# Picking columns in four groups of 16 lanes, and storing tiles in pairs, in a one-core attention and expert kernel

**Profile.** How to read it: one execution, slowest core, us unless ns; L and a number is a source line. 1 busy time by engine, 2 the same in 40 slices (tenths; PEclk the granted TensorE clock), 3 DMA queues, 4 the chain that set the end, 5 groups by cost and what they waited for, 6 DMA issues and landing times.

```text
span 212.9 us, 6686 instructions
## 1 busy us (share of the span) xinstructions
PE 197.8 (93%) x2592; PEld 146.5 (69%) x2593; DVE 153.5 (72%) x379; ACT 62.9 (30%) x145; POOL 85.8 (40%) x163
## 2 busy tenths in 40 slices
PE   6899999999999999999999999998999979999970
PEld 6887677888888888788877774434455755548770
DVE  2869999879779887988798643785470561769880
ACT  0311223133222222232232452132130382653510
POOL 2179946645545444565330210468530001121330
PEclk9999999999999999999999999999999996999998
DMA  5999999898886979699959999999400294002795
GB/s 132 267 250 242 281 247 321 233 273 229 279 273 186 304 208 273 165 310 280 310 153 398 419 375 439 414 432 430 187 3 0 93 347 154 2 0 74 248 369 207
DMA packets 22914, 52.18 MB, mean 245 GB/s; under 512 B 4832, under 2 KB 14560, under 8 KB 21856
## 3 DMA queue, kind: packets, MB, share of 16 engines
q1 hardware_dynamic: 19424, 46.48, 65.7%
q10 hardware_dynamic: 3456, 5.25, 8.8%
HBM read 46.99 MB, written 4.72 MB: 243 GB/s over the span
## 4 chain that ended last, share of the span: by engine, by line
PE 76%; DVE 9%; issue 4%; SPq 3%; DMA 3%; ACT 2%; DVEq 0%; ACTq 0%
PE ps L1452 11%; PE ps L1394 9%; PE ps L1475 6%; PE ps L1414 6%; PE ps L1603 5%; PE ps L1622 5%; PE ps L1483 4%; PE ps L1464 4%; PE ps L1428 3%; DMA raw<-rT 3%; PE ps L1684 2%; PE ps L1493 2%; SPq L478 2%; PE ps L1540 2%; PE ps L1794 2%
## 5 line engine op out<-in xcount | busy, mean ns | idle before, releaser
L640 POOL TENSOR_TENSOR kt<-raw,dec_k 128x512 f32<-128x512 f32 x23 | 36.5, 1585 | 37.7 <-PE ps L1394 25.6
L839 DVE TENSOR_TENSOR at<-ps,mask 128x1024 f32<-128x1024 f32 x24 | 29.2, 1216 | 1.4 <-PE ps L1394 1.4
L1157 ACT ACTIVATE xt<-ps 128x384 f32<-128x384 f32 x24 | 11.7, 490 | 61.2 <-PE ps L1483 43.3
L1394 PE MATMUL ps<-rt,kt 48*128 48x128 f32 x384 | 27.9, 285 | 0.9 <-DVE kt L858 0.6
L632 POOL TENSOR_TENSOR ks<-kn,dec_n 128x384 f32<-128x384 f32 x20 | 22.3, 1117 | 12.6 <-PE ps L1464 11.9
L1394 PEld LDWEIGHTS ps<-rt,kt 48*128 48x128 f32 x384 | 23.3, 187 | 5.0 <-issue 3.6
L1452 PE MATMUL ps<-at,vn 128*64 128x128 f32 x384 | 26.3, 279 | 0.0
L1452 PEld LDWEIGHTS ps<-at,vn 128*64 128x64 f32 x384 | 20.5, 136 | 4.7 <-issue 4.5
L820 DVE TENSOR_TENSOR rt<-raw,dec_r 128x512 f32<-128x512 f32 x24 | 18.2, 757 | 1.7 <-DMA raw<-rT 1.5
L1150 ACT ACTIVATE yt<-ps 128x512 f32<-128x512 f32 x24 | 14.3, 598 | 15.2 <-PE ps L1452 15.1
L842 DVE TENSOR_TENSOR rk<-raw 128x512 f32<-128x512 f32 x24 | 17.7, 739 | 0.3 <-PE ps L1428 0.3
(11 more groups left out here) (264 smaller groups left out, 338.7 us busy)
## 6 DMA issues: line engine op xcount, KB each, us to landing
w_first<-w1a SPq DMA_DIRECT2D x8, 768.0 KB, 6.0
w_first<-w2a SPq DMA_DIRECT2D x8, 768.0 KB, 6.5
a_slot<-w1a SPq DMA_DIRECT2D x4, 1536.0 KB, 14.7
x_slot<-w2a SPq DMA_DIRECT2D x3, 1536.0 KB, 13.2
out<-x SPq DMA_DIRECT2D x24, 192.0 KB, 2.3
kn<-k_nat SPq DMA_DIRECT2D x20, 192.0 KB, 5.2
vn<-v_nat SPq DMA_DIRECT2D x20, 192.0 KB, 5.7
raw<-kT ACTq DMA_DIRECT2D x20, 96.0 KB, 3.2
```

What stands on the lines that cost most here:

```text
L640: pool.tensor_tensor(kt[b % 2][:], k_raw[b], dec_k[:], ALU.mult).then_inc(kt_ready, 1)
L839: dve.tensor_tensor(at[i][:], scores.rearrange("p (h c) -> p h c", c=C), bcast(mask[:], 1, H), ALU.mult).then_inc(at_ready, 1)
L1394: last = pe.matmul(scores[:, (h * PAIRS + q) * C:(h * PAIRS + q + 1) * C], kt[i][rows, q, :], rt[i][rows, q, :], start=True, stop=True, sk ...
```

**Starting point.**

| quantity | value |
|---|---|
| median of 3 executions | 214.56 us (212.89 to 214.61) |
| profiled execution: its time, its span | 214.61 us, 212.9 us |
| granted TensorE clock, mean | 0.988 |
| TensorE busy | 197.8 us (93%) |
| VectorE busy | 153.5 us (72%) |
| ScalarE, GpSimd busy | 62.9 us (30%), 85.8 us (40%) |
| stores of the output | 24, of 192 KB each, median 2.3 us from issue to landing |

**Task.**

```python
def _moe2_ref(x, w_skip, w_gate, w1, w2):   # 8 experts, F = 1024
    do_compute = x @ w_skip > 0
    xc = x[do_compute]
    logits = xc @ w_gate
    e_idx = np.argmax(logits, axis=1)
    ...  # gate_w: the softmax probability of the chosen expert
    for e in range(E):
        mask = e_idx == e
        if not mask.any():
            continue
        h = np.maximum(xc[mask] @ w1[e], 0.0)
        y[mask] = gate_w[mask, None] * (h @ w2[e])
    out[do_compute] = xc + y
```

**Modification.** The picks of one round are no longer 64 lanes in two column groups but 16 for the lower and 16 for the upper four tiles of columns, in four column groups of 32, whose results together fill 128 partitions; the copy and the product that regrouped the picked rows are gone. The limit of picks per round is now 16 lanes for each residue of the column number and half. The work of the expert is placed elsewhere among the first outputs, on three engines; the count of routed tokens stands in the last stage; stores take two tiles each, but for the last two.

```diff
-    PICKS = HALF
-    ITEMS = F // PICKS
+    LANES = P // REP // 2
+    ITEMS = F // REP // LANES
-    SIDES = P // PICKS
+    SIDES = 2
-    U_COUNT = 12
+    U_G, U_ROWS, U_PICK = (7, 9, 11), 13, 18
+    COUNTED = 3
+    STORES = TILES // 2 + 1
...
-            return bank[(4, 6, 5, 7)[g % HB]]
+            return bank[(4, 7, 5, 6)[g % HB]]
...   # SyncE
                 for k in range(KD):
                     sp.dma_start(w1e[:, k], w1b_e[k]).then_inc(w1e_in[k], 16)
+                sp.wait_ge(w1e_in[0], fixed(ne * 16 + 16))
...
-            for u in range(TILES):
-                sp.wait_ge(*((y_pool, evacuated[u][1]) if by_pool(u) else evacuated[u]))
-                store(u, 1)
+            for u in range(0, TILES, 2):
+                for w in (u, u + 1):
+                    sp.wait_ge(*((y_pool, evacuated[w][1]) if by_pool(w) else evacuated[w]))
+                    if u == TILES - 2:
+                        store(w, 1)
+                if u < TILES - 2:
+                    store(u, 2)
...   # VectorE
             route(0)
             take_x2(by_vector[0])
-            dve.wait_ge(count_done, 1)
-            dve.tensor_reduce(near[:], by_expert(0), AX, ALU.max).then_inc(near2_ready, 1)
             route(1)
             take_x2(by_vector[1])
-            dve.wait_ge(count_done, 2)
-            dve.tensor_reduce(near2[:], by_expert(1), AX, ALU.max).then_inc(near2_ready, 1)
...
-                dve.tensor_reduce(row_count[:], mixed[:], AX, ALU.add).then_inc(row_ready, 1)
-                found_next(dve.tensor_tensor(in_row[:], bcast(mixed[:], 1, FT), before_in_row[:], ALU.mult), at + 4)
-                found_next(dve.tensor_reduce(in_row_sum[:], in_row[:], AX, ALU.add), at + 5)
                 dve.wait_ge(off_done, ne + 1)
-                found_next(dve.tensor_tensor(rank1[:], off_ps, in_row_sum[:], ALU.add), at + 6)
+                found_next(dve.scalar_tensor_tensor(out=rank1[:], in0=mixed[:], scalar=0.5, in1=off_ps, op0=ALU.mult, op1=ALU.add), at + 3)
...
             find_mixed(0)
             pick_next(0)
-            take_x2(by_vector[2])
+            most_mixed(0)
+            dve.wait_ge(gate_sum, 4)
+            dve.reciprocal(rs1[:], rs1[:]).then_inc(gate_sum, 1)
             take_g_part(0)
             pick_over(0)
-            dve.wait_ge(gate_sum, 4)
-            dve.reciprocal(rs1[:], rs1[:]).then_inc(gate_sum, 1)
-            count_items(0, 0.0)
+            take_x2(by_vector[2])
             low_of_g(0)
             take_x2(by_vector[3])
-            take_w_part(0)
             low_of_h(0, 0)
+            low_of_w(0)
             low_of_m(0)
-            low_of_w(0)
             low_of_h(1, 0)
...   # in the last stage, behind a group's additions
+                if g == COUNTED:
+                    take_count()
+                    count_items(0, 0.0)
...   # ScalarE
-            copies_of_x2(0, U_COUNT)
+            copies_of_x2(0, U_G[1])
             act.wait_ge(route_shift, 2)
             act.activation(ra[:], ra[:], ACT.Exp).then_inc(route_exp, 1)
-            copies_of_x2(U_COUNT, 14)
-            rows_of_g(0)
-            copies_of_x2(14, 18)
-            linear_part(0)
-            copies_of_x2(18, 22)
+            copies_of_x2(U_G[1], U_G[2])
             act.wait_ge(first_known, 1)
             e_first = load_first_expert(act)
+            rows_of_g(0)
+            copies_of_x2(U_G[2], U_PICK)
             high_of_g(0)
-            copies_of_x2(22, TILES)
-            act.wait_ge(room_set, 1)
+            linear_part(0)
+            copies_of_x2(U_PICK, 20)
             high_of_h(0, 0)
+            high_of_w(0)
+            copies_of_x2(20, TILES)
             high_of_m(0)
             gates_of(e_first)
-            high_of_w(0)
...   # TensorE: all eight tiles of columns in four column groups
+            def picked_w(n, half):
+
+                for o in range(half * REP, (half + 1) * REP):
+                    j = o % REP
+                    last = pe.matmul(wx_ps[SLOTS * j:SLOTS * (j + 1)], pick[:, o, :], wx[:, o, :], start=(half == 0), stop=(half == 1),
                                      skip_group_check=True)
...
-            def picked_rows(n):
-
-                pe.wait_ge(w_part_ready, n + 1)
-                pe.matmul(wx_ps, same_side[:].rearrange("p r s -> p (r s)"), w_part[:], start=True, stop=True).then_inc(wx_done, 1)
...
-            count(0)
-            first_outputs(U_EARLY, U_COUNT)
-            pe.wait_ge(near2_ready, 1)
-            count(1)
-            first_outputs(U_COUNT, 15)
-            product_g(0)
-            first_outputs(15, 17)
+            first_outputs(U_EARLY, U_G[0])
+            for k in range(KD):
+                product_g(0, [k])
+                if k < KD - 1:
+                    first_outputs(U_G[k], U_G[k + 1])
+            first_outputs(U_G[KD - 1], U_ROWS)
             columns_of_g(0)
-            first_outputs(17, 18)
+            first_outputs(U_ROWS, 15)
             offsets(0)
+            first_outputs(15, U_PICK)
+            picked_g(0, 0)
+            pe.wait_ge(wx_in[0], 16)
+            picked_w(0, 0)
+            columns_of_picked(0)
             linear_part(0)
-            first_outputs(18, 22)
-            picked_g(0, 0)
-            picked_w(0, range(FH))
-            first_outputs(22, TILES)
-            columns_of_picked(0)
-            picked_w(0, range(FH, FT))
+            first_outputs(U_PICK, 20)
             pe.wait_ge(g4_ready, 1)
             hidden(0, 0)
+            picked_w(0, 1)
             linear_rows(0)
-            picked_rows(0)
             hidden(1, 0)
+            first_outputs(20, TILES)
             pe.wait_ge(m4_ready, 1)
             hidden(2, 0)
...
                 second(g, 0, first_free)
                 if g + 3 < GROUPS:
                     hidden(g + 3, 0)
+                if g == COUNTED - 1:
+                    count()
```

More of the change, by code:

```diff
@@ L46, in build @@
     HB = 4
-    FOUND = 9
-    PICKS = HALF
-    ITEMS = F // PICKS
+    FOUND = 7
+    LANES = P // REP // 2
+    ITEMS = F // REP // LANES
     FJ = F // REP
     GW = SLOTS + 1
-    SIDES = P // PICKS
+    SIDES = 2
     AHEAD_RAW = NRAW - 1
@@ L56, in build @@
     U_EARLY, RL_EARLY, RL_EVERY = 5, 10, 3
+    U_G, U_ROWS, U_PICK = (7, 9, 11), 13, 18
+    COUNTED = 3
     RT = TILES // 2
-    assert C == P and B == GE == REP == P // SLOTS and HALVES == 2 and FT == 2 * REP and SIDES == 2
+    STORES = TILES // 2 + 1
+    assert C == P and B == GE == REP == P // SLOTS and HALVES == 2 and FT == 2 * REP and LANES * SIDES == SLOTS
     spot = [(nc.sbuf_base + 31) // 32 * 32]
@@ L198, in build @@
     routed = sb("routed", [P, TILES, E])
-    near, near2 = sb("near", [1, E]), sb("near2", [1, E])
+    near = sb("near", [1, E])
     exp_any = sb("exp_any", [1, E])
@@ L245, in build @@
     lin = sb("lin", [P, FT, SLOTS])
-    pick = sb("pick", [P, FT, PICKS])
+    pick = sb("pick", [P, FT, SLOTS])
     wx_hi, wx_lo = sb("wx_hi", [P, DM], F32R), sb("wx_lo", [P, DM], F32R)
     m_hi, m4 = sb("m_hi", [P, DM], F32R), sb("m4", [P, DM], F32R)
-    m_part, w_part = sb("m_part", [P, DM]), sb("w_part", [P, DM])
+    m_part = sb("m_part", [P, DM])
     g_row, g_sq = sb("g_row", [P, FJ]), sb("g_sq", [P, FJ])
@@ L252, in build @@
     g_hi, g4 = sb("g_hi", [P, P], F32R), sb("g4", [P, P], F32R)
-    order = sb("order", [P, PICKS])
+    order = sb("order", [P, SIDES, LANES])
     steps_of = sb("steps_of", [1, ITEMS - 1])
[L255 to L258, removed]
+    positive, g_sum, g_mean2, mixed, rank1 = (
+        sb(n, [P, FT]) for n in ("positive", "g_sum", "g_mean2", "mixed", "rank1"))
     most = sb("most", [1, 1])
@@ L333, in build @@
         found = sem("found")
-        pick_ready, g_part_done, g_part_ready, w_part_done, w_part_ready, gx_done, g_hi_ready, g4_ready = (
-            sem("pick_ready"), sem("g_part_done"), sem("g_part_ready"), sem("w_part_done"), sem("w_part_ready"),
-            sem("gx_done"), sem("g_hi_ready"), sem("g4_ready"))
+        pick_ready, g_part_done, g_part_ready, gx_done, g_hi_ready, g4_ready = (
+            sem("pick_ready"), sem("g_part_done"), sem("g_part_ready"), sem("gx_done"), sem("g_hi_ready"),
+            sem("g4_ready"))
         wx_done, wx_hi_ready, wx_lo_ready = sem("wx_done"), sem("wx_hi_ready"), sem("wx_lo_ready")
@@ L392, in build @@
         sums_ps, off_ps = bank[4][:, SMALL:SMALL + FT], bank[4][:, SMALL + FT:SMALL + 2 * FT]
-        total_ps = bank[4][0:1, SMALL + 2 * FT:SMALL + 2 * FT + 1]
+        total_ps = bank[4][0:1, SMALL + 2 * FT:SMALL + 2 * FT + REP]
+        count_ps = bank[5][0:1, 0:TILES * E]
         norms_ps = bank[5][:, NF - FT:NF]
@@ L397, in build @@
         g_part_ps = bank[7][:, FJ:FJ + GW]
-        w_part_ps, wx_ps = bank[6][:, 0:DM], bank[7][:, 0:DM]
+        wx_ps = bank[6][:, 0:DM]
         gx_ps = bank[7][:, 0:P]
@@ L575, in _, with load_expert @@
             sp.dma_start(w2_of[GE + 3].rearrange("p t d -> p (t d)"), w2v[GE + 3]).then_inc(w2_in[3], 16)
-            def load_expert(e):
```

(124 more changed lines are left out.)

14 lines of the change are left out of this document (4 added, 10 removed).

**Predicted.** Between the router and the last stage TensorE was taken to set the pace, with short waits for VectorE; at the end, store transfers bind. 214.56 - 2.2 + 2.2 + 0.2 gave about 214.8 us, range 212.7 to 216.4.

**After the run.** Slower: a run takes 1.1% more time than it did.

The kernel after took 217.38 us (median of 12 executions, 214.68 to 219.62), the kernel before 216.49 us in its 12 (212.89 to 222.97). The ratio after to before is 1.011, with a 95% interval of 1.006 to 1.017: slower by 1.1%, about 2.4 us. All ratios here leave out the slow executions of each kernel, those more than 1.5% above its fastest, so they are not the ratios of the medians. Predicted were 214.8 us against 214.56, a ratio of 1.001. A part of the scatter lies ahead of the change: the attention's last masked scores begin at 117.9 us in the profile before, at 120.6 us in that after, and at 117.0 to 120.0 us in the others, with the same code.

A forecast was written before the change was run, and what follows sets the result against it.

The forecast's parts named there:

- What goes away: Between router and last stage: picked rows cost about 1.4 us less, regrouping and a wait go; first combine product 2 to 2.5 us earlier.
- What the copies cost: VectorE's copies of tiles 13, 19 and 22 wait behind later products; g4 to m4 grows from 3.1 to about 5.3 us.
- The step that failed: Ahead of the last stage: the gain of about 2.2 us is spent on the longer way from g4 to m4.
- within half a microsecond: The last stage, which waits for m4, starts no more than half a microsecond from where it did before.
- The tail: Stores at 366 GB/s from 204 on bind; pairing brings nothing; VectorE's count and table add 1.2 us, all but 0.2 hidden.
- The other side: TensorE reaches outputs 13, 19, 22 early, VectorE never held; last stage 2 us earlier, 212.7 us; faster by over 1%: 0.20.

**Why the prediction was nearly right in its mechanism and wrong in its size.**

**The main cause.** The change really shortens TensorE's work before the last stage (it was busy for 20.8 us up to `m4` before, and for 16.8 us with the change and the copies moved), but the copies of tiles 13, 19 and 22 to `x2` stand in VectorE's program ahead of steps on which TensorE waits, while the outputs that they copy are now issued late. With tile 13's copy alone put behind the search for mixed columns the kernel was back at 0.997 of before (0.992 to 1.002). With all three put later (and ScalarE's high part of m moved ahead of its own last copies) it took 209.68 us, 0.972 of before, instead of 1.011, and `m4`, which the last stage waits for, came 5.9 us earlier. Against a profile of the kernel after in which two added products kept the clock up, the order was worth 4.6 us; the rest is TensorE's lower clock. No run puts the late copies into the kernel before, so how much of the gain over it needs the change is not shown.

**What goes away.** The prediction said that four column groups halve the time of the picked rows, that the regrouping product and the wait for the second count go, and that the first combine product comes 2 to 2.5 us earlier. In the profile of the kernel after it came 2.0 us earlier (18.56 us behind the router product's release, 20.58 before). In the second profile of the same code up to `m4`, that of the variant with single stores, it came 0.5 us earlier (20.11 us). So the size was met in one of two executions, and there as a sum whose parts came out otherwise. The four picked tiles took 1.28 us, at half clock, where half of the 1.34 us for eight was expected; at the full clock they took 0.65 us. With the clock held up by two added products that nobody reads, `g4` was ready 17.3 us behind the release instead of 18.5. And with the copies moved the combine product came 5.9 us earlier than before (14.71 us).

**What the copies cost.** The prediction named all three copies and their order. It priced only what stands behind `g4`: the way from there to `m4` was to grow from 3.1 to 5.3 us, and it grew to 5.1 us, which is right. The delays by the copies of tiles 13 and 19 ahead of `g4` it named without a price. At the full clock they are the larger part: `g4` came 17.29 us behind the release with the copies in place and 13.51 us with them moved, 3.8 us, and the way from `g4` to `m4` took 5.10 and 4.24 us, 0.9 us.

**The step that failed.** The prediction set a gain of 2.2 us, up to the combine product, against a growth of 2.2 us behind it, and found nothing left. The growth was counted from the wrong event: the gain ends at the combine product, the growth was taken from `g4`. Before, `g4` lay ready at 187.93 us, 0.74 us before TensorE took it at 188.67, and after TensorE took it at once. From the product on, the way to `m4` grew from 2.36 to 5.06 us, by 2.7 and not by 2.2. The gain, in turn, had no term for TensorE's clock, and was 2.0 us in one profile and 0.5 in the other. So `m4` came 0.68 us later than before in one and 2.2 us later in the other, where the prediction had "within half a microsecond" and counted zero.

**What was left out: the clock.** The prediction had no term for TensorE's granted clock. The kernel before loses it too, but for 3.4 us in its profile, and not in every execution: of 38 executions of it that were recorded beside the experiments, 13 had a mean clock of 0.991 or more and one of 0.982 or less (3.4 us at half clock take 0.008 off the mean). Of the 24 executions of the kernel after and of its variant with single stores, the highest mean was 0.988, and 13 had 0.982 or less. One such execution was profiled: 6.8 us at half clock instead of 3.4, and 1.5 us more up to `m4`. So none of the 24 escaped it, and a good half had the long form. If the kernel after has the two lengths about equally often, its part behind the router's release averages 46.3 us, (45.4 + 47.2) / 2. The kernel before has 44.8 us with its stretch, and an estimate of 1.3 us less without it: its product with `w1` took 2.64 us where three chunks at full clock take 1.71, and the output behind it 0.94 us where one at full clock takes 0.56. Without the stretch in 13 of 38 executions that makes 44.4 us on average and a difference of about 1.9 us, or 0.9%, which lies within the measured interval of 0.6 to 1.7%. The estimate was not tested by a run of its own, and it is not the whole of the scatter: the 13 executions of the kernel before with the higher clock have a median of 213.54 us and the 25 others 216.17, which is more than 1.3 us apart. With the wait of 1.4 us filled by two products that nobody reads, the clock stayed up in the profile and `m4` came 1.2 us earlier, but the whole time, 1.005 of before with an interval of 0.9998 to 1.011, does not decide.

**The tail.** The prediction said that the stores' bandwidth binds, that pairing brings nothing, and that the count on VectorE costs 0.2 us of the whole. From `m4` VectorE's last addition came 0.66 us later, and the end came about 0.7 us sooner behind it, so the tail as a whole changed by less than 0.1 us; with single stores it was 22.0 us against 21.8. Right, with the 0.2 us too much.

**The other side.** A last stage that begins 2 us earlier was called the strongest way to a faster kernel, on the condition that VectorE is never held. The condition was not met by the change. With the copies moved it was, and `m4` came 5.2 us earlier than before, more than twice what was put on it. TensorE was busy for 4.1 us less up to `m4`, a part of it (1.3 us by the estimate above) because the clock stayed up in that profile, and idle for 1.1 us less; the wait of 1.4 us for the router's second half, which the kernel before has, is gone with the count.

**What stays open.** What exactly lowers the clock. It fell behind a wait of 1.4 us in both kernels, and with that wait filled it stayed up in the profile; but six of the ten executions with the filled wait have a mean clock of 0.985 to 0.989, as the kernel after has with one stretch. And with tile 13's copy moved the wait was gone, the longest left in that part was 0.5 us, and it still fell for 3.4 us. Between them stand very small products, of 4 and 8 columns. The Trainium skill ("TensorE: Matmul & The Clock Gate", section "What's actually happening") says that the lower rate is the default and that activity releases it, between two rates only. The profiles agree as far as they go: 3 us stretches read 0.50 or 1.00, with mixtures of both at the edges.

**What to carry to other kernels.**

When products are moved on one engine, look at what each in-order engine that serves it has to take first: three copies that could wait, placed ahead of steps that could not, cost 4.6 us here at the full clock. Add a gain and a loss only when both are counted from the same event, and ask whether the earlier step was already waiting for its engine. And read the granted clock of each stretch before and after: here work behind waits of 0.5 to 1.4 us ran at half speed for 3.4 or 6.8 us, and for how long differed from one execution to the next.

**What was not expected of the hardware.**

- The same code up to `m4` spent 3.4 us at half clock in one profiled execution and 6.8 us in another, which cost 1.5 us more.
- With 36 more instructions in TensorE's program (6,690 in all against 6,654) the kernel ended 7.6 us behind the last addition instead of 5.1, in a part that they do not touch; with 8 more it did not (5.1 us). The cause is open.
- The clock also fell, for 3.4 us, in a kernel whose longest TensorE wait ahead of it was 0.5 us.
